# Fused attention and gated layers: down-sampled keys and queries in a second pair of tiles, their sums made a group ahead

### Which function is being tuned?

```python
# q, k, v: (4, 8, 576, 64) float32
q_d = q.reshape(B, H, Sd, 4, D).mean(axis=3)     # the same for k_d, v_d; Sd = 144
out_d = sm_attn(q_d, k_d, v_d)                   # softmax(q k^T / sqrt(D)) v
out_up = np.repeat(out_d, 4, axis=2)
mask = np.abs(pos[:, None] - pos[None, :]) < 4
out_local = softmax(where(mask, scale * q @ k.T, -1e9)) @ v
x = out_up + out_local                           # -> (2304, 512)
xn = x / rms(x) * rms_g
x = silu(xn @ w_gate) * (xn @ w_val) @ w_out     # d_ff 1536
x = max(x @ w_in, 0) ** 2 @ w_out2               # d_ff 2048
```

### What was edited?

`qd` and `kd` become two tiles each, one for even and one for odd groups; the pair of even groups takes room that was padding. `sum_four` of a group waits for the scores of the group before the last one only. The tables of places are now in units `g` of the whole sequence: the sums of keys and queries of groups 1, 2 and 3 are made at 6 to 9, 14 to 17 and 23 to 26, instead of at 10, 11, 13, 14, then 19, 20, 22, 23, then 28, 29, 31, 32. The halves of the sums of values lie two units apart, and those of group 2 move from 20 and 21 to 17 and 19.

```diff
-SUM_FOUR_AT = ((2, 3, 4, 5), (1, 2, 4, 5), (1, 2, 4, 5), (1, 2, 4, 5))
-POOL_V_AT = ((5, 6), (14, 15), (20, 21), (23, 24))
-KEEP_V_AT = ((6, 7), (15, 16), (21, 22), (24, 25))
+SUM_FOUR_AT = ((2, 3, 4, 5), (6, 7, 8, 9), (14, 15, 16, 17), (23, 24, 25, 26))
+POOL_V_AT = ((5, 7), (13, 15), (17, 19), (23, 25))
+KEEP_V_AT = ((6, 8), (14, 16), (18, 20), (24, 26))
...
-        sb("pad1", [128, 2779], stack=att)
+        qd = [sb("qd0", [128, NH, SDP], stack=att), None]
+        kd = [sb("kd0", [128, NH, SD], stack=att), None]
+        sb("pad1", [128, 2779 - NH * (SDP + SD)], stack=att)
         qs[1] = sb("qs1", [128, NH, SW], stack=att)
         kp[1] = sb("kp1", [128, NH, SW], stack=att)
-        qd = sb("qd", [128, NH, SDP], stack=att)
-        kd = sb("kd", [128, NH, SD], stack=att)
+        qd[1] = sb("qd1", [128, NH, SDP], stack=att)
+        kd[1] = sb("kd1", [128, NH, SD], stack=att)
...
-            nc.vector.memset(qd[:, :, SD:], 0.0).then_inc(zeroed, 1)
+            for x in range(2):
+                last = nc.vector.memset(qd[x][:, :, SD:], 0.0)
+            last.then_inc(zeroed, 1)
...
-                    ready(dve, qk_done, NU * b)
+                    ready(dve, qk_done, NU * (b - 1))
                 h = slice(n // 2 * 2, n // 2 * 2 + 2)
                 if n % 2 == 0:
-                    src, dst = kp[b % 2][:, h, HALO:HALO + S], kd[:, h, :]
-                else:
-                    src, dst = qs[b % 2][:, h, 0:S], qd[:, h, 0:SD]
+                    src, dst = kp[b % 2][:, h, HALO:HALO + S], kd[b % 2][:, h, :]
+                else:
+                    src, dst = qs[b % 2][:, h, 0:S], qd[b % 2][:, h, 0:SD]
...
-                if i in SUM_FOUR_AT[b]:
-                    sum_four(b, SUM_FOUR_AT[b].index(i))
+                for v in range(NG):
+                    for n in range(4):
+                        if SUM_FOUR_AT[v][n] == g:
+                            sum_four(v, n)
...
-                                      qd[halves[x], 2 * p + h, QD * a:QD * a + 64],
-                                      kd[halves[x], 2 * p + h, :], start=True, stop=True, skip_group_check=True)
+                                      qd[b % 2][halves[x], 2 * p + h, QD * a:QD * a + 64],
+                                      kd[b % 2][halves[x], 2 * p + h, :], start=True, stop=True, skip_group_check=True)
```

### Where does the old version spend its time?

The page is one execution under the profiler, slowest core; times in us unless marked ns, Lnnn a source line. Parts: engine busy times, 40 slices in busy tenths (PEclk is TensorE's granted clock), DMA queues, the critical chain, the costliest instruction groups (busy, mean ns, idle before and its releaser), DMA issues.

```text
span 965.4 us, 17673 instructions
## 1 busy us (share of the span) xinstructions
PE 933.0 (97%) x6152; PEld 833.9 (86%) x6152; DVE 632.1 (65%) x912; ACT 427.5 (44%) x1043; POOL 577.6 (60%) x623
## 2 busy tenths in 40 slices
PE   6998989999999999999999999999999999999998
PEld 5664768899998999989999998989898989989896
DVE  6567594678887568876555686757774456845353
ACT  3574466644465634455444464434342325333221
POOL 3285376778787777677676675555654445544520
PEclk9999958999999999999999999999999999999999
DMA  9641000221111111111111122121103101030101
GB/s 275 201 136 43 3 26 31 78 84 57 58 60 46 50 44 46 44 44 44 44 45 44 51 81 89 44 88 44 45 30 102 41 26 45 22 110 22 45 0 66
DMA packets 54288, 59.27 MB, mean 61 GB/s; under 512 B 5640, under 2 KB 46008, under 8 KB 54200
## 3 DMA queue, kind: packets, MB, share of 16 engines
q1 hardware_dynamic: 52616, 56.96, 19.1%
q10 hardware_dynamic: 1584, 1.18, 0.5%
HBM read 53.40 MB, written 4.72 MB: 60 GB/s over the span
## 4 chain that ended last, share of the span: by engine, by line
PE 76%; DVE 3%; issue 1%; ACT 1%; POOL 0%; DMA 0%; ACTq 0%; DVEq 0%
PE bank L1527 42%; PE bank L1582 20%; PE bank L1557 14%; DVE xs L1136 1%; ACT xs L793 0%; DVE prod L1208 0%; ACT wst L759 0%; DVE vt L1202 0%; POOL wst L629 0%; PE bank L1537 0%; DVE wo L1247 0%; DVE wst L1143 0%; DMA out_dram<-xT 0%; DVE gt L1202 0%; ACT xT L875 0%
## 5 line engine op out<-in xcount | busy, mean ns | idle before, releaser
L1527 PE MATMUL bank<-xs,wst 128*128 128x384 f32 x2520 | 503.9, 339 | 5.7 <-DVE vt L1202 2.8
L1527 PEld LDWEIGHTS bank<-xs,wst 128*128 128x128 f32 x2520 | 441.0, 188 | 30.2 <-issue 10.1
L629 POOL TENSOR_TENSOR wst<-wraw,wst 128x256 fp32r<-128x256 f32 x240 | 229.6, 976 | 144.8 <-ACT wst L759 143.5
L1582 PE MATMUL bank<-wo,gs 128*128 128x512 f32 x864 | 218.4, 393 | 1.4 <-ACT xT L875 0.8
L1557 PE MATMUL bank<-hb,wo 128*128 128x512 f32 x864 | 189.1, 336 | 1.3 <-DVE hb L1220 1.3
L1582 PEld LDWEIGHTS bank<-wo,gs 128*128 128x128 f32 x864 | 160.4, 188 | 29.8 <-DVE gs L1241 1.1
L1557 PEld LDWEIGHTS bank<-hb,wo 128*128 128x128 f32 x864 | 146.0, 188 | 10.0 <-issue 1.6
L1202 DVE TENSOR_TENSOR vt<-u,bank 128x384 f32<-128x384 f32 x120 | 66.3, 553 | 123.8 <-PE bank L1527 123.6
L759 ACT CAST wst<-wraw 128x256 fp32r<-128x256 f32 x360 | 123.7, 407 | 5.6 <-DMA wraw<-w_dram 4.1
L612 POOL TENSOR_TENSOR wraw<-wraw,stage 128x256 f32<-128x256 f32 x60 | 49.7, 828 | 99.3 <-DMA wraw<-w_dram 99.1
L837 ACT ACTIVATE sig<-gt 128x384 f32<-128x384 f32 x72 | 37.8, 526 | 125.3 <-DVE gt L1202 124.2
(11 more groups left out here) (115 smaller groups left out, 1014.8 us busy)
## 6 DMA issues: line engine op xcount, KB each, us to landing
wraw<-w_dram SPq DMA_DIRECT2D x180, 128.0 KB, 2.3
stage<-w_dram SPq DMA_DIRECT2D x60, 128.0 KB, 2.1
woraw<-w_dram SPq DMA_DIRECT2D x28, 256.0 KB, 2.9
out_dram<-xT SPq DMA_DIRECT2D x18, 256.0 KB, 2.8
vwin<-v_dram SPq DMA_DIRECT2D x32, 128.0 KB, 7.8
kp<-k_dram SPq DMA_DIRECT2D x3, 1152.0 KB, 8.4
qs<-q_dram SPq DMA_DIRECT2D x3, 1152.0 KB, 11.0
kp<-k_dram SPq DMA_DIRECT2D x2, 448.0 KB, 7.3
```

The costliest lines, as they stand in the source:

```text
L629: nc.gpsimd.tensor_tensor(b[:, 1, :], w_source(w, p), b[:, 0, :].bitcast(fp32), ALU.subtract).then_inc(wlp_done, 1)
L1527: last = mm(XY[s % 2][:, 0:HC], wst[:, u % 2, p, pw, 128 * k:128 * k + 128], xs[:, p, px, k, :], start=(p not in CONTINUES and i == 0 and ...
L1582: last = mm(ACC[t][:, :], gs[:, v % 2, m, px, 128 * t:128 * t + 128], wo[:, 2 * j + m, pw, :], start=(j == 0 and n < 18 and i == 0), stop= ...
```

### How long did it take before?

| | |
|---|---|
| time, median of 3 | 966.68 us (966.58 to 966.94) |
| the profiled execution | 967.1 us, span 965.4 us |
| PE busy | 933.0 us, 97% |
| VectorE (DVE) busy | 632.1 us, 65% |
| ScalarE (ACT) busy | 427.5 us, 44% |
| GpSimd (POOL) busy | 577.6 us, 60% |
| chain that ended last | PE 76%, DVE 3%, issue 1%, ACT 1% |

### What happened to the run time?

Change in run time: -1.5%.

The changed kernel took 951.71 us (951.18 to 952.86) against 966.63 us, both medians of four executions: a ratio of 0.985, with a 95% interval of 0.9833 to 0.9867. That is 14.5 us less by the ratio; the traces, with spans of 965.4 and 949.5 us, differ by 15.9 us. The range held the time and the direction was right; the gain forecast was 9.5 us.

What follows compares the result with a forecast made beforehand. The whole span was taken as PE's, with PE waiting in turn for VectorE in attention, where the change acts. Gains of 4 + 1.5 + 1 + 1 + 2 = 9.5 us gave 957.2 us, range 949 to 964.

Steps and rivals of the forecast that it cites:

- Attention's savings reach the end: Attention, about the first 165 us: time saved there reaches the end, as the products behind it are limited by PE.
- In group 3, 4 us from a shorter VectorE chain and 1 to 2 us from the clock: Group 3: about 5.2 us leave a saturated VectorE stretch, gaining 4 us, plus 1 to 2 us from a longer high clock.
- In groups 1 and 2, about 1 us each from the sums: Groups 1 and 2: moving reductions of keys and queries gains about 1 us each; in group 1 PE is already 18.71 of 20 us busy.
- The premise: Groups 1, 2 and 3: twelve reductions, 15.6 us, leave local units where VectorE is nearly full; most land in down-sampled units.
- The halves two units apart: of 5.2 us of waits I count 2 us: Sums of values: VectorE empties the bank between spaced halves; of PE's five waits, 5.2 us, 2 us count as path time.
- The way feared: Attention: reductions ahead of down-sampled units' maxima wait for loads, PE's clock falls another 25 us stretch, 971 us; slower had 0.07.

### Why was the prediction right in its direction and short in its size?

The main cause of the measured gain is the new places of the halves of the sums of values: TensorE (PE) makes these sums in two halves through one PSUM bank, which VectorE must copy out before the next half may start. Moved alone they gave 8.7 us of 14.5 (956.22 us beside 965.27, uncertain by 1.4 us); group 2's pair accounts for about half of that, since putting it alone back at units 20 and 21 cost 4.1 us (uncertain by 2.3). The second cause is the last group's sums of keys and queries: putting these alone back cost 4.6 us (uncertain by 2.6).

1. "Attention's savings reach the end": right. The changed kernel reached the last unit's maxima 15.2 us earlier in the traces (143.3 to 128.1 us), and the part behind it took 821.4 us against 822.1. Of the 15.2 us, 1.5 lie before unit 6, where the two kernels have nearly the same work and the granted clock differed.

2. "In group 3, 4 us from a shorter VectorE chain and 1 to 2 us from the clock": right in sum. The last group's sums alone are worth 4.6 us; the traces have 30.9 us against 26.4 for its units. These 4.6 us are less than the 5.2 us of the four reductions, so no run shows a gain from the clock on top. The clock fell to half in that stretch with and without the change. It costs time behind unit 35's start, where PE is busy throughout (818.3 us for the rest with 2 us of it at half clock in one trace, 822.1 with 9 in another), but the traces have it at half there for nearly as long after the change (8 us) as before it (9 us). That the two terms add up so well is in part luck.

3. "In groups 1 and 2, about 1 us each from the sums": right within what the runs resolve. The premise was slightly off: of the twelve reductions moved, nine left local units and three (at 14, 23 and 32) left units that are down-sampled themselves. The kernel with all moved sums back and the one with group 3's back differ by 1.2 us, and group 2's alone back cost 0.4 us, both inside the intervals. VectorE's busy share of 17.91 of 20 us was no sign that it held the path there.

4. "The halves two units apart: of 5.2 us of waits I count 2 us": this is the step that failed. The term measured 8.7 us when moved alone, with group 2's pair at its new place. The sum took the waits of one engine and discounted them, while the hand-over puts the two engines' work in series. With the pair alone back at 20 and 21, PE waited 1.79 us, but VectorE then idled for 4.22 us in the same unit, and that step took 7.0 us instead of 2.2. In the kernel before it was 8.7 us: a reduction stood in front of the copy, PE waited 2.54 us, the clock then fell to 0.50, and the second half took 4.22 us instead of 2.76. Not all of the step is lost, since its neighbours got shorter: with the pair back, units 9 to 28 took 2.7 us more in the trace. The idle 5.87 us of VectorE in front of the next maxima was in the trace of before, 1.11 busy us of 5 at 85 us, and was a sign that the term of 2 us was too small. It isn't a price: with the pair adjacent at units 17 and 18 VectorE idled for 4.22 us in the step, and only 0.8 us was lost.

5. The two parts were added as if independent. Moved alone, the sums gave 2.5 us and the halves 8.7, together 11.2; the change gave 14.5; the 3.3 us between them are uncertain by 2.5. What the trace of the sums moved alone shows fits: with adjacent halves, a reduction moved into a down-sampled unit stands in front of the copy that PE waits for: the waits for the bank rose from 5.2 to 7.3 us, and units 6 and 7 were 8.8 us apart instead of 5.8, 1.3 us of it the reduction and 1.7 us a clock that fell to 0.50 after a wait of 1.83 us. That spacing the halves is what makes the moved sums cheap in groups 0, 1 and 3 is read from this trace; no run put their spacing back alone. The Trainium skill, in the page "TensorE: Matmul & The Clock Gate" (section "Architectural detail: the array is 16× 32×32, not 1× 128×128"), says that VectorE's queue is a strict first-in first-out; the trace agrees: with the sums moved alone, the first half was in the bank at 25.58 us, and its copy ran at 28.86 us, right behind the reduction that began at 27.60.

6. The way feared, a second long stretch at half clock and 971 us, did not come: between 40 and 110 us the granted clock was 1.00 throughout in the changed kernel, where before it fell to 0.65 and 0.50 at 84 to 87 us.

Two things stay open: how group 2's 4 us divide between spacing and place (with the pair adjacent at units 17 and 18 only 0.8 us came back, inside the interval), and what spacing alone is worth in groups 0, 1 and 3, which no run took apart. With the halves moved alone, the trace has 7.6 us of its shorter time in units 18 to 24, around group 2's old place.

### What carries over to other kernels?

Where two engines work in step, a single buffer handed back and forth can cost more than the wait that is listed: look for the partner's idle time in the same unit, here 5.87 us of VectorE beside 2.54 us of PE. Then compare the unit starts over several units, since the neighbours can give much of it back. Before moving other work in front of the copy that empties such a buffer, see whether the producer's next turn waits for that copy, and place that turn a unit later. Moving work off a busy engine pays where it is full without a gap (4.6 of 5.2 us in the last group) and hardly at all where it merely looks busy (about 1.2 us of 10.4 in the two groups in front, less than the intervals resolve).

### What did the runs show of the hardware?

The granted clock of one and the same stretch differed between executions. Up to unit 22 the changed kernel and the one with group 3's sums back have the same work, yet the clock at 20 to 25 us was 0.66 in the first and 1.00 in the second:

```profile
20.00:25.00 5.00, 5.00 (x38) 2.40 (x34) 4.89 (x9) 2.70 (x10) 1.68 (x2) 0.66 1.10 282
```

```profile
20.00:25.00 5.00, 5.00 (x71) 2.85 (x65) 4.90 (x9) 2.73 (x10) 1.81 (x2) 1.00 1.12 291
```

Unit 6's maxima began at 26.7 and 25.3 us, and at 28.2 us in the kernel before, with 0.50 there. The Trainium skill, in "TensorE: Matmul & The Clock Gate" (section "What's actually happening"), says that the clock monitor runs freely and isn't reset by a kernel's start; the traces fit that. Of the 15.9 us between the traces before and after, 1.5 lie in that stretch and are probably not the change's. Behind unit 35's start the same holds: 818.1 us for the rest with 2 us at half clock, 821.9 us with 10. So differences of 2 to 4 us between single traces shouldn't be read as an effect without the unit starts and the clock beside them.

The clock also fell or held after waits of PE of the same length. In the kernel with only the sums moved, the 4.46 us groups of sums of values follow waits of 1.83 and 1.82 us, and groups of 2.76 us, at full clock, follow waits of 1.79 and 1.82 us.
